# A delta-rule attention with two mixture stages on one core: zero rows, expert tiles, Gram blocks and the last routing batch rearranged

## The chip, the cores and the metric

The kernel runs on one core of a Trainium2 chip. The metric is the device time of one execution in microseconds (us); less is better.

## The reference

```python
def _attn_ref(q, k, v, beta):                 # q, k, v: 4 x 8 x 768 x 48
    k_n = k / (np.linalg.norm(k, axis=-1, keepdims=True) + 1e-06)
    for t in range(S):
        y[:, :, t] = np.einsum('bhd,bhde->bhe', q[:, :, t], state)
        v_old = np.einsum('bhde,bhd->bhe', state, kt)
        state = state + bt[:, :, :, None] * np.einsum('bhd,bhe->bhde', kt, vt - v_old)

def _moe_ref(x, w_gate, w_noise, noise, w1, w2):   # x: 3072 x 384, 8 experts, width 1024
    noisy_logits = x @ w_gate + np.log1p(np.exp(x @ w_noise)) * noise
    top2 = np.argpartition(-noisy_logits, 2, axis=1)[:, :2]
    # softmax over the two; out[row] += weight * (relu(x[row] @ w1[e]) @ w2[e])

def _moe2_ref(x, w_in, w_out):                # width 2048
    h = x @ w_in
    return (h * np.clip(h + 3.0, 0.0, 6.0) / 6.0) @ w_out
```

The output of each goes into the next.

## The kernel before

Four stages follow each other, each a block of its own: at a block's end every engine waits for all others.

**Attention (lines 118 to 849).** 768 steps are 12 chunks of 64 steps; the loop runs from chunk -4, since work on keys runs up to three chunks ahead. All 32 heads of a chunk lie in tiles of 128 partitions. For chunk x, TensorE (PE) forms the Gram matrices of its keys (`k_k`, three chunks ahead), ScalarE (ACT) copies them to `KK`, and the diagonal 16 x 16 blocks of them are inverted by `solve`: chunk 0 on VectorE (DVE), all others on GpSimd (POOL). The blocks have to change partitions, so they go through memory on SP's queue: `gram_out` writes the whole Gram image in two DMAs (L312), `gram_blocks_in` reads the blocks out of it in four (L318, pieces of 64 bytes), `inverse_out` (L323) and `inverse_half_in` (L279, eight DMAs) take the inverse back. `merge_gram` (L743) is the first that needs it, one turn of the loop later. SP does one turn in this order: Gram of c+3 out, its blocks in, inverse of c+2 out, and in.

**Routing inside attention.** After each chunk, `turn_y` and `logits` give the router's logits of its 256 rows (two row tiles of 128). In batches (chunks 0 to 6, 7 to 8, 9 to 10) DVE takes logits, `noisy_logits`, `best`, `best_index`, `picks`; PE's `batch_ranks` sums the picks; DVE's `ranks` and `slots_of` give each row its slot in its expert's region of `expert_in` (`xs`), and POOL scatters the rows there by indirect DMA. Batches 0 and 1 are done completely in attention. Of batch 2 (chunks 9 and 10) the picks are made in the last chunk (c = 11).

**The routing stage (lines 911 to 1113).** It ranks batch 2 (`rank_sums(TS, TA)`, then `ranks` and `slots_to_rows` on DVE), makes logits, picks and ranks of the last chunk's two row tiles (these are put in front of each region), and works out a table of tiles. POOL scatters 8 + 4 row tiles. As rows of an expert are worked on in tiles of 270, the last tile reads beyond the rows; SP writes 270 rows of zeros behind each of the eight experts' rows (L956), waits for all eight, for the table and for all scatters, and loads the first tile `xin` (L962).

**Experts (lines 1116 to 1353).** Here 24 tiles of 270 rows: load (`xin`, 90 partitions, three rows each), turn, up, relu, down, turn back, store to `expert_out` (`ys`). The load of tile T+2 is issued when `turn_x` of tile T+1 is done. POOL loads (L1152) and splits the weights of the next expert. The rest of the block is the same loop.

**Dense (lines 1356 to 1594).** POOL gathers the two expert rows of each token, DVE combines them, PE turns them and does two matmuls, six groups of 512 rows.

Of the kernel before, what the change touches and what calls it, by code (L numbers as in the profile page):

```python
# [117 lines left out]
def attention(nc, dims_of, q, k, v, beta, gate, noise, img_k, img_i, xs, ys, xall, ident, rt, region_rows, raw, raw0_loaded, first_weights, scattered):  # L118
# [19 lines left out]
    with ExitStack() as ctx:  # L138
# [42 lines left out]
        gx = sb("gx", [P, BP, DM])  # L181
        rt_bank = sb("rt_bank", [P, 2 * TA * E])
# [60 lines left out]
        picks_ready = sem("picks_ready")  # L243
        ranks_ready = sem("ranks_ready")
# [9 lines left out]
        def batch_at(c, off):  # L254
            for b, (lo, hi) in enumerate(BATCHES):
                if c == hi + off:
                    return b
            return None

# [49 lines left out]
        def _(sp):  # L309
            def gram_out(x):  # L310
                for half in range(2):
                    sp.dma_start(img_k[:, U * C * half:U * C * (half + 1)],  # L312
                                 KK[x % 3][rows(half), :, :].rearrange("p u t -> p (u t)")).then_inc(kk_out, 16)

            def gram_blocks_in(x):
                for blk in range(NBK):
                    pitch = img_k.shape[1]
                    sp.dma_start(Ain[x % 2][2 * U * blk:2 * U * blk + 2 * U, :, :],  # L318
                                 bass.AP(img_k.tensor, blk * (BK * pitch + BK), [[C, 2 * U], [pitch, BK], [1, BK]])
                                 ).then_inc(diag_in[x % 2], 16)  # L320
# [16 lines left out]
            for c in range(FIRST, NCH):  # L337
                x, y = c + 3, c + 2
                if there(x):
                    sp.wait_ge(kk_ready, BP * (x + 1))  # L340
                    wait(sp, diag_in[(x - 1) % 2], 16 * NBK * ((x + 1) // 2))
                    gram_out(x)
                if there(x):
                    wait(sp, solved, x - 1)
                    sp.wait_ge(kk_out, 32 * (x + 1))
# [86 lines left out]
        def _(act):  # L432
# [17 lines left out]
            for c in range(FIRST, NCH):  # L450
# [14 lines left out]
                if c >= 0:  # L465
                    copy_u(c, x0_mm, u0_ready)
                b = batch_at(c, 0)
                if b is not None:
# [5 lines left out]
                    nc.scalar.activation(t1, t2, ACT.Ln, bias=1.0).then_inc(ln_out, 1)  # L474
                if c >= 0:
                    copy_u(c, x1_mm, u_ready)
                if there(c + 3):
                    x = c + 3
                    wait(act, kk_out, 32 * (x - 2))
# [29 lines left out]
        def _(dve):  # L509
# [35 lines left out]

            for x in range(3):
# [5 lines left out]
            for c in range(FIRST, NCH):  # L552
                if c >= 0:
# [9 lines left out]
                    if c >= 1:  # L563
                        m = c - 1
                        dve.wait_ge(logits_mm, c)
                        V.tensor_copy(rt["lg"][:, BP * m:BP * m + BP, :].rearrange("p t e -> p (t e)"),
                                      banks[GB + 1][:, 0:BP * 2 * E]).then_inc(lg_ready, 1)
                        r = batch_at(c, 0)
                        if r is not None:
                            dve.wait_ge(lg_ready, c)  # L570
                            magnitude(nc, rt, E, BP * BATCHES[r][0], BP * BATCHES[r][1]).then_inc(exp_in, 1)
                    b = batch_at(c, 1)
                    if b is not None:
                        lo, hi = (BP * t for t in BATCHES[b])
                        at = BP * 2 * E
                        dve.wait_ge(ranks_mm, b + 1)
                        V.tensor_copy(rt_bank[:, 2 * lo * E:2 * hi * E], banks[GB + 1][:, at:at + 2 * (hi - lo) * E]).then_inc(ranks_ready, 1)
# [15 lines left out]
                b = batch_at(c, 1)  # L593
# [1077 lines left out]
```

## Time and profile before

| what | us |
|---|---|
| runs of the kernel | 1323.8, 1323.2, 1319.1; median 1323.2 |
| the profiled execution, its own time | 1320.03 |
| its span, first to last instruction | 1317.9 |
| attention | 0 to 346.6 |
| routing stage, to the first expert matmul | 346.9 to 387.3 |
| experts | 387.3 to 870.6 |
| from experts to the first dense matmul | 870.6 to 895.8 |
| dense | 895.8 to the end |

The table's bounds are starts of instructions in the timeline. In the rows below, a timeline line gives the start, the duration, the engine (SPq is SP's DMA queue), the line of the kernel, the operation, what it writes and reads, and in brackets how long the engine was idle and what released it. A merged line (x8) covers several instructions and the gaps between them. A line of windows gives bounds, length, busy us (and count) of PE, weight loads, DVE, ACT and POOL, PE's granted clock (1.00 is full), the busy share of the DMA engines and GB/s.

### The profile page before, as it was taken

How to read it: one execution, taken by the hardware profiler on the slowest of the kernel's cores; microseconds unless marked ns; L12 is line 12 of the kernel's file. 1: busy time of each engine (PE TensorE's matmuls, PEld its weight loads, DVE VectorE, ACT ScalarE, POOL GpSimd, SP SyncE). 2: the span in 40 equal slices, each digit the busy share in tenths (PEclk: the TensorE clock that was granted, in tenths of full speed). 3: DMA queues.
4: the chain of work that ended last, by engine and by line, in shares of the span. 5: the costliest groups of instructions: out<-in, count | busy, mean ns of one | idle time of the engine just before them, and what ended most of it. 6: DMA issues, size and time to landing. Idle time of an engine off the chain costs nothing. (4 is left out here: it accounts for less than half of the span.)

```text
span 1317.9 us, 34206 instructions
## 1 busy us (share of the span) xinstructions
PE 1208.4 (92%) x14720; PEld 1149.2 (87%) x14721; DVE 473.8 (36%) x1118; ACT 364.6 (28%) x754; POOL 425.4 (32%) x526
## 2 busy tenths in 40 slices
PE   4899999989629999999999999948999999999998
PEld 4898988888529999999999999947989898989897
DVE  5333333433542332332222322334343434333422
ACT  3122212321502222222222222232232323232322
POOL 3635335456417345270707153323101010100000
PEclk8889989898859999999999999978999999999999
DMA  5546446468463141413323231412011111110101
GB/s 167 106 102 152 108 94 154 87 204 282 132 211 121 51 140 32 146 44 128 95 83 119 70 127 44 146 49 72 24 41 32 36 36 36 36 36 0 24 0 24
DMA packets 121992, 118.37 MB, mean 90 GB/s; under 512 B 81079, under 2 KB 103109, under 8 KB 121509
## 3 DMA queue, kind: packets, MB, share of 16 engines
q1 hardware_dynamic: 103125, 57.30, 17.6%
q0 software_dynamic: 12624, 47.19, 10.5%
q10 hardware_dynamic: 6144, 12.39, 3.0%
q8 instruction: 82, 1.34, 0.4%
q14 instruction: 17, 0.14, 0.0%
HBM read 73.50 MB, written 43.35 MB: 89 GB/s over the span
## 5 line engine op out<-in xcount | busy, mean ns | idle before, releaser
L1267 DVE SCALAR_TENSOR_TENSOR hlo<-mbank,hhi 128x270 fp32r<-128x270 f32 x192 | 84.5, 440 | 321.0 <-ACT hhi L1210 321.0
L1330 PE MATMUL mbank<-hhi,whi 128*128 128x270 f32 x576 | 168.1, 292 | 0.0
L1210 ACT ACTIVATE hhi<-mbank 128x270 fp32r<-128x270 f32 x192 | 76.1, 396 | 326.3 <-PE mbank L1319 326.3
L1330 PE MATMUL mbank<-hlo,whi 128*128 128x270 f32 x576 | 165.8, 288 | 0.0
L1330 PE MATMUL mbank<-hhi,wlo 128*128 128x270 f32 x576 | 165.7, 288 | 0.0
L1146 POOL TENSOR_TENSOR whi<-raw,unit 128x6144 fp32r<-128x6144 f32 x8 | 83.4, 10423 | 248.0 <-PE mbank L1330 236.6
L1518 DVE SCALAR_TENSOR_TENSOR xall<-xall,mbank 128x512 f32<-128x512 f32 x96 | 66.1, 689 | 237.9 <-ACT xall L1454 237.9
L1454 ACT ACTIVATE xall<-mbank,three 128x512 f32<-128x512 f32 x96 | 66.1, 689 | 269.6 <-PE mbank L1553 269.6
L1416 POOL DMA_INDIRECT xall<-expert_out,slots x48 | 48.2, 1004 | 279.8 <-DVE xall L1477 228.0
L1567 PE MATMUL mbank<-whi,ghi 128*128 128x384 f32 x384 | 131.5, 342 | 0.1
L1567 PE MATMUL mbank<-whi,glo 128*128 128x384 f32 x384 | 129.8, 338 | 0.0
L1567 PE MATMUL mbank<-wlo,ghi 128*128 128x384 f32 x384 | 129.8, 338 | 0.0
L1319 PE MATMUL mbank<-xThi,whi 128*128 128x270 f32 x576 | 107.0, 295 | 6.0 <-issue 6.0
L1330 PEld LDWEIGHTS mbank<-hhi,wlo 128*128 128x128 f32 x576 | 109.4, 190 | 0.0
L1330 PEld LDWEIGHTS mbank<-hhi,whi 128*128 128x128 f32 x576 | 108.8, 189 | 0.0
L1330 PEld LDWEIGHTS mbank<-hlo,whi 128*128 128x128 f32 x576 | 108.7, 189 | 0.0
L1148 POOL TENSOR_TENSOR wlo<-raw,whi 128x6144 fp32r<-128x6144 f32 x8 | 107.4, 13424 | 0.7
L1319 PE MATMUL mbank<-xTlo,whi 128*128 128x270 f32 x576 | 105.0, 291 | 0.0
L1319 PE MATMUL mbank<-xThi,wlo 128*128 128x270 f32 x576 | 104.2, 290 | 0.0
L1319 PEld LDWEIGHTS mbank<-xThi,whi 128*128 128x128 f32 x576 | 85.4, 192 | 6.4 <-issue 6.4
L1553 PE MATMUL mbank<-zThi,whi 128*128 128x512 f32 x288 | 84.7, 403 | 1.3 <-DVE zTlo L1485 1.3
L1319 PEld LDWEIGHTS mbank<-xThi,wlo 128*128 128x128 f32 x576 | 85.4, 191 | 0.0
(236 smaller groups left out, 2163.1 us busy)
## 6 DMA issues: line engine op xcount, KB each, us to landing
raw<-in_moe_w POOLq DMA_DIRECT2D x14, 1536.0 KB, 9.1
xin<-expert_in SPq DMA_DIRECT2D x25, 405.0 KB, 3.7
expert_out<-yb SPq DMA_DIRECT2D x24, 405.0 KB, 3.2
gram_image<-KK SPq DMA_DIRECT2D x24, 256.0 KB, 3.5
inverse_blocks<-F SPq DMA_DIRECT2D x12, 512.0 KB, 4.6
qT<-in_q ACTq DMA_DIRECT2D x9, 512.0 KB, 6.5
out<-xall SPq DMA_DIRECT2D x48, 96.0 KB, 2.1
vin<-in_v ACTq DMA_DIRECT2D x10, 384.0 KB, 4.3
```

The costliest lines, as they stand in the source:

```text
L1146: nc.gpsimd.tensor_tensor(whi[par][:, :], raw[:, :], unit[:, 0:1].to_broadcast([P, WC]), ALU.mult).then_inc(hi_split, 1)
L1148: nc.gpsimd.tensor_tensor(wlo[par][:, :], raw[:, :], whi[par][:, :].bitcast(F32), ALU.subtract).then_inc(w_ready, 1)
L1210: nc.scalar.activation(hhi[:, f, :], bank[UB + b][:, 0:TE], ACT.Relu).then_inc(hhi_done[b], 1)
L1267: nc.vector.scalar_tensor_tensor(out=hlo[:, f, :], in0=bank[UB + b][:, 0:TE], scalar=0.0, in1=hhi[:, f, :].bitcast(F32), op0=ALU.max, op1= ...
L1319: last = nc.tensor.matmul(bank[UB + b][:, 0:TE], w[par][:, j * F + f * P:j * F + f * P + P], x[:, j, :], start=(n == 0), stop=(n == 3 * JD ...
L1330: last = nc.tensor.matmul(bank[YB + j][:, 0:TE], w[par][:, WH + f * DM + j * P:WH + f * DM + (j + 1) * P], h[:, f, :], start=(f == 0 and n ...
L1416: pool.indirect_dma_start(gy[:, r, x, :], None, ys, bass.IndirectOffsetOnAxis(ap=slots[x][:, t:t + 1], axis=0)).then_inc(gathered[r], 16)
L1454: nc.scalar.activation(tb[:, b, :], bank[b][:, :], ACT.Relu, bias=three[:, 0:1]).then_inc(relu_done[b], 1)
L1518: nc.vector.scalar_tensor_tensor(out=gf[:, b, :], in0=tb[:, b, :], scalar=6.0, in1=bank[b][:, :], op0=ALU.min, op1=ALU.mult).then_inc(g_dr ...
L1553: last = nc.tensor.matmul(bank[b][:, :], w[0][:, j * F2 + f * P:j * F2 + f * P + P], x[:, j, :], start=(k == 0), stop=(k == 3 * JD - 1))
L1567: last = nc.tensor.matmul(bank[4 + r][:, 0:DM], g[:, f % GR, r * P:(r + 1) * P], w[1][:, f * DM:(f + 1) * DM], start=(f == 0 and k == 0), ...
```

## The change

- Gram: each of the eight 16-row strips of `KK` (four blocks, two halves) goes out by a DMA of its own, only its diagonal blocks, in pieces of 64 bytes; the blocks come in by one DMA of 128 x 1 KB. Per turn SP issues 8 + 1 DMAs in place of 2 + 4.
- Routing batch 2: in the last chunk PE does the logits of chunk 10 ahead of `k_state`, DVE takes them first, and does noisy logits and picks between its two copies of `Un`; PE ranks after `k_k`'s place (`batch_ranks` behind the fill, ahead of `scores_u`), DVE does ranks and slots as its last work of the block. ACT gets one small Exp ahead of the last chunk, and does Exp and Ln ahead of its copy of `Un`. The routing stage loses the rank sums, ranks and slots of that batch; POOL scatters its eight row tiles without a wait.
- Zeros: only expert 0's are written in the routing stage; the other seven are written by SP at the start of the experts' block, ahead of the load of the second tile, which waits for them. The tile of zeros is 90 x 1152 (was 90 x 384, read three times).
- Tiles: a partition of a tile holds three rows that follow each other (one run of 4608 bytes; was three runs of 1536), for zeros, loads and stores.
- `yT` and `yb` lie in `xall`. At the experts' end ACT copies its part of the dense weights before it waits for the last store, and not after.

```diff
@@ attention
-            eng.wait_ge(diag_in[x % 2], 16 * NBK * (x // 2 + 1))
+            eng.wait_ge(diag_in[x % 2], 16 * (x // 2 + 1))
...
             def gram_out(x):
-                for half in range(2):
-                    sp.dma_start(img_k[:, U * C * half:U * C * (half + 1)],
-                                 KK[x % 3][rows(half), :, :].rearrange("p u t -> p (u t)")).then_inc(kk_out, 16)
+                for blk in range(NBK):
+                    for half in range(2):
+                        at = C * half + BK * blk
+                        sp.dma_start(bass.AP(img_k.tensor, (2 * blk + half) * U * BK * BK, [[BK, BK], [BK * BK, U], [1, BK]]),
+                                     KK[x % 3][at:at + BK, :, BK * blk:BK * blk + BK]).then_inc(kk_out, 16)
             def gram_blocks_in(x):
-                for blk in range(NBK):
-                    pitch = img_k.shape[1]
-                    sp.dma_start(Ain[x % 2][2 * U * blk:2 * U * blk + 2 * U, :, :],
-                                 bass.AP(img_k.tensor, blk * (BK * pitch + BK), [[C, 2 * U], [pitch, BK], [1, BK]])
-                                 ).then_inc(diag_in[x % 2], 16)
+                sp.dma_start(Ain[x % 2][:, :, :], img_k.rearrange("p (t s) -> p t s", t=BK)).then_inc(diag_in[x % 2], 16)
@@ attention, ACT
+                if c + 1 == BATCHES[LAST][1]:
+                    act.wait_ge(warm_set, 1)
+                    nc.scalar.activation(warm[:, :], warm[:, :], ACT.Exp)
@@ attention, DVE
             for c in range(FIRST, NCH):
+                if batch_at(c, 0) == LAST:
+                    logits_out(c)
...
                     V.tensor_copy(Un[:, H:U, :].rearrange("p u d -> p (u d)"), banks[XB + 1][:, 0:DM]).then_inc(u0_ready[1], 1)
+                if batch_at(c, 0) == LAST:
+                    noisy_of_batch(LAST)
+                    picks_of_batch(LAST)
...
+                if b == LAST:
+                    ranks_out(LAST)
+                    rows_of_batch(LAST)
@@ attention, PE
             for c in range(FIRST, NCH):
+                if batch_at(c, 0) == LAST:
+                    logits(c - 1)
                 if c >= 1:
                     k_state(c)
...
+                if batch_at(c, 0) == LAST:
+                    batch_ranks(LAST)
                 if c >= 0:
                     if c + 1 < NCH:
                         state(c)
                     scores_u(c)
@@ routing stage, SP
-                for e in range(E):
-                    row = sp.value_load(table[0:1, PAD + e:PAD + e + 1], min_val=0, max_val=E * region_rows - TE)
-                    sp.dma_start(xs[bass.ds(row, TE), :].rearrange("(r p) d -> p r d", p=PR),
-                                 zpad[:, :].unsqueeze(1).to_broadcast([PR, RE, DM])).then_inc(padded, 16)
-                sp.wait_ge(padded, 16 * E)
+                pad(sp, 0)
+                sp.wait_ge(padded, 16)
@@ routing stage, POOL
-                nc.gpsimd.memset(zpad[:, :], 0.0).then_inc(zpad_ready, 1)
+                nc.gpsimd.memset(zpad[:, :, :], 0.0).then_inc(zpad_ready, 1)
...
-                        pool.wait_ge(xslots_ready, 2 * b + x + 1)
+                        if b == 1:
+                            pool.wait_ge(xslots_ready, x + 1)
@@ routing stage, DVE
-                dve.wait_ge(ranks_done, 1)
-                src, last = ranks(nc, rt, E, TS, TA, bank[3], link)
-                link(last)
-                slots_to_rows(TS, TA, 0)
-                link(V.tensor_tensor(rt["carry"][:, :], rt["carry"][:, :], src[:, TA - TS - 1, :], ALU.add))
@@ experts, SP
                 total = number(sp, STA + E, E, MALL)
+                for e in range(1, E):
+                    pad(sp, e)
                 row = number(sp, ROW + 1, 0, E * region_rows - TE)
+                sp.wait_ge(padded, 16 * E)
                 sp.wait_ge(x_filled[JD - 1], 1)
                 load(row)
@@ experts, ACT, its end
                 act.wait_ge(raw_loaded, 16 * 2 * E)
+                nc.scalar.copy(whi[1][:, 0:WC // RD], raw[:, 0:WC // RD]).then_inc(wout_hi, 1)
                 act.wait_ge(y_stored, total * 16)
-                nc.scalar.copy(whi[1][:, 0:WC // RD], raw[:, 0:WC // RD]).then_inc(wout_hi, 1)
+                nc.scalar.copy(all_stored[:, :], unit[:, :])
```

## Rows read from the trace of the kernel before

**Rows 1.** Page, head and part 2: busy tenths in 40 slices of the span.
```profile
span 1317.9 us, 34206 instructions
...
PE   4899999989629999999999999948999999999998
```

**Rows 2.** Waits, 0 to 400: us in total, times, longest.
```profile
PE mbank L1289 <- DMA xin<-expert_in: 25.3, 1, 25.3
```

**Rows 3.** Timeline, SP queue, 250 to 480: start, us, line, tiles, count.
```profile
352.88 17.14 SPq L956 DMA_DIRECT2D expert_in<-zpad  x8
378.94 0.40 SPq L962 DMA_DIRECT2D xin<-expert_in  x1
384.45 23.77 SPq L1167 DMA_DIRECT2D xin<-expert_in  x2
```

**Rows 4.** Windows 347 to 403, then 380 to 395.
```profile
358.00:363.00 5.00, 0.00 (x0) 0.00 (x0) 4.31 (x27) 0.41 (x2) 3.78 (x5) 0.50 0.95 282
...
386.00:389.00 3.00, 1.68 (x7) 1.71 (x8) 2.46 (x10) 0.00 (x0) 0.00 (x0) 0.50 1.04 394
```

**Rows 5.** Timeline, all engines, 330 to 432: the routing stage.
```profile
346.93 0.41 POOL L966 MEMSET zpad<- 90x384 f32 x1 [9.09 <-POOLq L138]
...
350.81 0.98 POOL L974 DMA_INDIRECT expert_in<-xall,rt_xslot  x1 [3.32 <-DVE rt_xslot L115]
...
352.42 0.21 ACT L994 ACTIVATE rt_t<-rt_t 128x16 f32<-128x16 f32 x1 [0.51 <-DVE rt_t L56]
...
359.64 0.28 DVE L115 CAST rt_xslot<-rt_slotf 128x2 int32<-128x2 f32 x1
...
365.30 0.96 POOL L974 DMA_INDIRECT expert_in<-xall,rt_xslot  x1 [0.30 <-issue]
...
365.44 5.09 DVE L1016 TENSOR_TENSOR wlo<-raw,whi 128x1536 fp32r<-128x1536 f32 x3
...
382.65 1.61 PE L1289 MATMUL mbank<-ident,xin 90*128 90x90 f32 x9 [25.27 <-DMA xin<-expert_in]
```

**Rows 6.** Timeline, DVE, 300 to 347: ranks of batch 1, copy and picks in chunk 11.
```profile
325.26 0.17 DVE L94 COPY ra_tot<-rt_bank 128x32 f32<-128x32 f32 x1
...
328.24 0.17 DVE L115 CAST rt_xslot<-rt_slotf 128x4 int32<-128x4 f32 x1
...
342.88 0.56 DVE L584 COPY Un<-bank 128x384 f32<-128x384 f32 x1 [2.60 <-PE bank L679]
...
345.77 0.19 DVE L85 TENSOR_TENSOR rt_both<-rt_oh 128x32 f32<-128x32 f32 x1
```

**Rows 7.** Timeline, all engines, 330 to 432: end of the last chunk.
```profile
342.76 1.35 PE L769 MATMUL bank<-ident 128*128 128x96 f32 x10
...
346.16 0.48 ACT L490 COPY xall<-bank 128x384 f32<-128x384 f32 x1 [0.46 <-PE bank L699]
```

**Rows 8.** Timeline, 0 to 75: the first Gram's way out and back.
```profile
14.56 1.16 SPq L312 DMA_DIRECT2D gram_image<-KK  x2
...
23.62 0.42 DVE L290 TENSOR_TENSOR Ain<-Ain,bneg 128x256 f32<-128x256 f32 x1 [7.79 <-DMA Ain<-gram_image]
```

**Rows 9.** Timeline, SP queue, 40 to 250: one chunk's turn.
```profile
89.46 1.09 SPq L312 DMA_DIRECT2D gram_image<-KK  x2
94.32 2.87 SPq L318 DMA_DIRECT2D Ain<-gram_image  x4
...
102.32 5.59 SPq L279 DMA_DIRECT2D inv<-inverse_blocks  x8
```

**Rows 10.** Timeline, PE, 40 to 130 and 400 to 412: an inverse used; tile 2 turned.
```profile
114.92 2.07 PE L743 MATMUL bank<-inv,KK 64*64 64x32 f32 x64
...
406.79 0.86 PE L1289 MATMUL mbank<-ident,xin 90*128 90x90 f32 x9
```

**Rows 11.** DMA issues: queue, count, KB each, median us to landing.
```profile
inv<-inverse_blocks SPq DMA_DIRECT2D x46, 64.0 KB, 4.9
```

**Rows 12.** Timeline, 868 to 897: the copy behind the last store.
```profile
876.09 1.47 ACT L1226 CAST whi<-raw 128x1536 fp32r<-128x1536 f32 x1 [4.36 <-DMA expert_out<-yb]
```

More of the change, by code:

```diff
@@ L258, in batch_at @@
             return None
+        LAST = len(BATCHES) - 1
         def rows(half):
@@ L562, in _ @@
                             V.tensor_tensor(new, src, banks[XB + bp][:, 0:DM], ALU.subtract).then_inc(vp_ready, 1)
[L563 to L577, printed above, removed]
+                    if c >= 1 and batch_at(c, 0) != LAST:
+                        logits_out(c)
+                    if batch_at(c, 1) is not None:
+                        ranks_out(batch_at(c, 1))
                     dve.wait_ge(x0_mm, BP * c + 2)
                     V.tensor_copy(Un[:, H:U, :].rearrange("p u d -> p (u d)"), banks[XB + 1][:, 0:DM]).then_inc(u0_ready[1], 1)
+                if batch_at(c, 0) == LAST:
+                    noisy_of_batch(LAST)
+                    picks_of_batch(LAST)
                 if there(c + 4) and c > -2:
@@ L592, in _ @@
                             V.tensor_tensor(st, banks[XB + half][:, 0:DM], st, ALU.add).then_inc(s_ready, 1)
-                b = batch_at(c, 1)
-                if b is not None:
-                    lo, hi = (BP * t for t in BATCHES[b])
-                    dve.wait_ge(ranks_ready, b + 1)
-                    src, last = ranks(nc, rt, E, lo, hi, rt_bank[:, 2 * lo * E:2 * hi * E], rt_link)
-                    rt_link(last)
-                    rt_link(V.tensor_tensor(rt["carry"][:, :], rt["carry"][:, :], src[:, hi - lo - 1, :], ALU.add))
-                    for y in range(2):
-                        slots_of(nc, rt, E, lo, hi, rt["region"][:, :], rt[f"xslot{y}"], y, rt_link).then_inc(xslots_ready, 1)
-                        dve.wait_ge(xslots_ready, 2 * b + y + 1)
+                if batch_at(c, 1) is not None:
+                    rows_of_batch(batch_at(c, 1))
                 if there(c + 4) and c > -2:
@@ L631, in _ @@
                                     ).then_inc(t32_ready, 1)
-                if b is not None:
-                    best_index(nc, rt, lo, hi, rt_link)
-                    picks(nc, rt, E, lo, hi, rt_link).then_inc(picks_ready, 1)
+                if b is not None and b != LAST:
+                    picks_of_batch(b)
+                if b == LAST:
+                    ranks_out(LAST)
+                    rows_of_batch(LAST)
         @block.tensor
@@ L792, in batch_ranks @@
                 lo, hi = (BP * t for t in BATCHES[b])
-                pe.wait_ge(gx_ready, BP * (BATCHES[b][1] + 1))
+                pe.wait_ge(gx_ready, BP * min(BATCHES[b][1] + 1, NCH - 1))
+                wait(pe, lg_ready, BATCHES[b][1] if b == LAST else 0)
                 n = (hi - lo) * E
@@ L812, in _ @@
                     batch_ranks(batch_at(c, 1))
-                if c >= 1:
+                if c >= 1 and batch_at(c, 0) != LAST:
                     logits(c - 1)
@@ L908, in mixture, with pad @@
         w_ready = sem("w_ready")
+        padded = sem("padded")
         wout_hi = sem("wout_hi")
+        def pad(eng, e):
+            row = eng.value_load(table[0:1, PAD + e:PAD + e + 1], min_val=0, max_val=E * region_rows - TE)
+            eng.dma_start(xs[bass.ds(row, TE), :].rearrange("(p r) d -> p r d", p=PR), zpad[:, :, :]).then_inc(padded, 16)
         rt = dict(rt)
```

84 lines of the change are left out of this document (58 added, 26 removed).

## The prediction

> **What bounds the kernel now.** I read the page first. PE is busy nine tenths or more of the time in the expert and dense stages, and attention is nearly filled too; the one deep hole is at slices 11 and 12 [rows 1]. The change touches PE's own work nowhere in the two long stages, so it can only move holes: the routing stage, the start, the step from experts to dense, and whatever new hole it makes.
>
> The waits of the first 400 us name the big hole: PE sits 25.3 us until the first tile of rows has come [rows 2]. Then SP's queue: the eight writes of zeros take from 352.88 to 370.02, and the load goes out at 378.94, when the last of them has landed, 8.9 us after it was issued [rows 3]. The DMA engines are at 0.95 of their time then, moving 282 GB/s, while a stretch of plain weight loads reaches 394 [rows 4]. DVE has the table ready at 365.4, just ahead of its last splits, and POOL issues its last scatter at 365.30 [rows 5]. So the zeros, and nothing else, release the load: everything else is ready some 9 us earlier. That is the prize.
>
> **The part in the routing stage.** Seven of the eight writes leave, and the load then waits for the latest of three others. Each moves, because the last chunk gets longer.
>
> (a) End of attention. PE's rank sums of batch 2 come behind the fill that ends at 344.11 [rows 7]. For two small matmuls, the semaphores and a copy I take 0.8 us, an estimate between nothing and the 1.35 us of ten wider matmuls [rows 7]. Then DVE does ranks and slots, which for a batch of the same four row tiles took from 325.26 to 328.41, 3.15 us [rows 6]: it is done at 344.1 + 0.8 + 3.15 = 348.1, where before the block ended with ACT's copy at 346.64 [rows 7]. The block ends +1.5 us later; bounds +0.7 to +2.5. The picks ahead of it take DVE from the end of its copy of `Un`, 342.88 + 0.56, to 345.96, 2.5 us [rows 6]. They now stand ahead of that copy, where DVE sat idle for 2.60 us [rows 6]; they just fit, and the second copy is not waited for until the fill ends. If they did not fit, each microsecond over would be one more here. The logits that move ahead of `k_state` were on PE's path one step later anyway, so they cost nothing; the same holds for ACT's extra Exp, since ACT waits for PE there.
>
> (b) The chain of DVE in the routing stage loses the 3.3 us for which POOL had waited [rows 5], but not all of that is won: ACT came free only at 352.42 - 0.51 = 351.91 for its Exp [rows 5], behind a weight split. So the chain can start only 0.5 us earlier against the block's start: +1.5 - 0.5 = +1.0 in time. The slots of the last rows are there at 359.92 + 1.0 = 360.9, the table at 366.4, DVE's last split ends at 370.53 + 1.0 = 371.5.
>
> (c) POOL: its tile of zeros is three times as long, 1.2 us in place of 0.41 [rows 5] (three times at most), so its first scatter starts at 350.81 - 3.32 + 1.5 + 0.8 = 349.8. One scatter goes out each 1.32 us ((365.30 - 350.81) / 11, [rows 5]), eight take until 360.4, the next waits for its slots until 361, and the last starts at 365.0.
>
> (d) The load. No row shows how long a scatter takes to land. From below I take 3.7 us, the first tile's own load (378.94 to 382.65, [rows 3, 5]); from above 8.9, the last zeros' under full engines [rows 3]. I take 3.7, since the traffic beside it falls from 5.6 MB (8 x 0.41 for zeros, 12 x 0.2 for scatters) to 2.8 MB over about the same time. So the load goes out at 368.7 and the tile is there at 372.4. The block itself ends with DVE at 371.5. PE's turn moves from 382.65 to 372.4: **-10.2 us**. Bounds: -5 (scatters land after 8.9) and -11 (the block's end alone counts).
>
> **The part behind it: zeros that have moved.** In the experts' block SP does the seven writes from 372.4 on, each with a table read ahead; eight took 17.14 us, 2.14 each [rows 3]. With one read ahead, the last is issued at 372.4 + 1 + 15 = 388.4. POOL's weight loads (3.1 MB) run at the same time. All bytes together, 3.1 + 2.9 = 6.0 MB, take 15 us at 394 GB/s and 21 us at 282 [rows 4], so they are through between 388 and 395. The last zeros have landed 3.7 to 8.9 us after their issue, 392 to 397, and behind them on SP stands the load of the second tile, another 3.7: 396 to 401. PE turns that tile at 406.79 [rows 10], now 396.6. So this wait takes **+1 us**, bounds 0 and +5. If the cover (the first tile's 20 us on PE) were gone, the whole 24 us would lie open.
>
> **The Gram's way.** At the start nothing hides it. From the first DMA at 14.56 to DVE's solve at 23.62 it takes 9.06 us [rows 8]. Out: two issues (1.16 us) become eight. For one issue the rows give 0.58 [rows 8] and 0.70 (5.59 / 8, [rows 9]), so the last goes out 3.5 to 4.5 us later than now; in: four issues (2.87 us, [rows 9]) become one, 2 us less, and its landing has no small pieces queued ahead of it. I take **+0.7 us**, bounds -1 and +3. The two sides meet in what a write in pieces of 64 bytes costs, and no row shows one.
>
> In the loop the same trade lies beside PE's work. Gram out starts at 89.46, blocks in at 94.32, inverse in at 102.32 to 107.91 [rows 9], which lands a median 4.9 us later [rows 11], at 112.8; PE uses it at 114.92 [rows 10]. That is 2.1 us of slack, the same in three of eleven chunks (1, 3 and 7); the others have 3 to 16. The balance per turn is +3.5 for the issues, -2.4 for blocks in (2.87 to 0.5), and less in front of the inverse's own write: about +1 at most, inside the slack. Cost 0; bounds 0 and the rival below.
>
> **Experts to dense.** ACT's 1.47 us copy stood behind the last store's landing at 876.09 [rows 12]. It goes ahead of it, into 4.36 us of idle; a copy of one element takes its place, 0.2 us as an estimate. **-1.3 us**, bounds -1.0 and -1.5. Runs of 4608 bytes for 1536 in loads and stores: hidden by 20 us of PE a tile, 0; `yT` and `yb` in `xall` change no time.
>
> **The sum.** -10.2 + 1.0 + 0.7 - 1.3 = -9.8 us. The profiled execution took 1320.03 (span 1317.9 [rows 1] and 2.1 around it), so 1310.2; the median of the runs shown is 1323.2, 3.2 above it, and with the same step I predict 1323.2 - 9.8 = **1313.4**.
>
> **Rivals.** A, the second tile comes late: the zeros' last landing, the 8.9 us of a loaded queue, is 397 or later, with a third more per write than 2.14 it is 402, the load 406, and PE stands still for 9 us. For it: one queue, 6 MB, the same kind of writes as before. Against it: DMA share at the weight loads leaves 394 GB/s. Typical price +5 on the sum: 1318. Chance 0.17.
>
> B, the first load is not released by what I say: scatters land late (8.9 us), or the table read takes its time: PE turns at 377.6. 1318.5. For it: no row shows a scatter's landing. Against: half of the traffic is gone. Chance 0.10. With it goes the case that the zeros were no cover of their own: then the load goes out barely earlier, 1322.
>
> C, slower: the Gram's 2048 pieces of 64 bytes go into memory slowly. The place is the turn of SP in each chunk; it decides when the way grows by over the 2.1 us of slack. The read side moves 4096 pieces per inverse in about 8 to 10 us (5.59 of issue and 4.9, [rows 9, 11]); were writes twice as dear a piece, 2048 would take that, some 7 us more than now. Then three chunks give 5, four more 3 to 5, the others less, together 27: 1323.2 - 9.8 + 27 = 1340. Even at +4.5 us per turn the gain is eaten. Against it: the old Gram wrote 512 KB a turn, the new one 128. Chance 0.06.
>
> For C there is a rule. The Trainium skill, DMA: Bandwidth & Descriptors, section Specifications, has 512 bytes as the least transfer at line rate, and says that below it the DMA does a read-modify-write. No write to memory in this trace is below 512 bytes, so no run here shows it yet. By that rule the outcome would be C's; without it, +0.7.
>
> D, the edits of attention hold something up (picks between the copies of `Un`, logits first), 3 to 8 us: 1317 to 1321. Chance 0.06.
>
> **How the numbers follow.** The forecast (1310 to 1316) has 0.61. It gives "faster by over 0.5%" (below 1316.6; about what a measurement of this kernel can tell from no change) nearly all of it; A, B and D give 0.15 there and 0.18 to the middle; C gives 0.05 of slower. So 0.76, 0.19, 0.05. The range for 8 in 10 goes from 1308.5 (the low bounds of the start and of the load together) to 1319 (A and B at their typical price).
>
> **What would show it.** In the profile after: the wait of PE's first turn down from 25.3 to about 14; the first load out at 368 to 370; one write of zeros in the routing stage and seven behind 373; PE's idle ahead of the second turn 0 to 5 us (A if more); attention ending at 348.4 (+1.5, and +0.7 of the start); DVE's first solve near 24.3; no wait of PE for inverse blocks (C if there is one); ACT's copy ahead of the last store's landing. I am wrong if the first tile's turn is not between 371 and 378, or if the start moves by over 3 us.

## The result and the profile after

The changed kernel takes 1301.4 us (median of three runs, 1298.8 to 1301.4) and the kernel before, beside it, 1323.5 (four runs). The ratio is 0.9834, with a 95% interval of 0.9804 to 0.9863: 22 us faster. Forecast were 9.8, and the time lies below the range. Throughout the document ratios and medians leave out the runs that took over 1.5% longer than the fastest of the same kernel, so here a fourth run of the changed kernel, at a mean clock of 0.55.

| us, from one profiled execution each | before | after | after minus before | forecast |
|---|---|---|---|---|
| start to POOL's zeros (attention) | 346.9 | 339.4 | -7.5 | +2.2 |
| from there to the turn of the first tile | 35.7 | 23.9 | -11.9 | -12.4 |
| first tile's turn to the first expert matmul | 4.7 | 4.8 | +0.1 | 0 |
| experts and the step to dense | 508.5 | 506.2 | -2.3 | -0.3 |
| dense | 422.1 | 422.7 | +0.6 | 0 |
| span | 1317.9 | 1296.9 | -21.0 | -9.8 |

All rows but the first came within 2 us of the forecast. The first missed by 9.7 us, nearly all of the error. (The forecast's 348.4 for the end of attention holds its +1.5 alone; with the start's +0.7, as in the table, it would be 349.1. The -12.4 is the -10.2 of the tile's turn, less the +1.5 and +0.7 that attention was to grow.)

The head of the page, PE's and the DMA engines' slices, and what was moved [rows 1]:

```profile
span 1296.9 us, 34250 instructions
...
PE   4899999989569999999999999939999999999998
...
DMA  4445345368364132331314141431111101110101
...
HBM read 73.50 MB, written 38.63 MB: 86 GB/s over the span
```

The hole at slices 11 and 12 is smaller and has its low point one slice earlier. 38.63 MB are written to HBM; before it was 43.35. The 4.7 MB less are the full Gram image, twelve times 512 KB, against 128.

The waits of PE from 360 to 420 (what waits, for what: us in total, times, longest), [rows 2]:

```profile
PE mbank L1325 <- PEq L956: 13.8, 1, 13.8
PE mbank L1355 <- issue: 3.2, 1, 3.2
PE mbank L1325 <- DMA xin<-expert_in: 0.8, 1, 0.8
```

The wait ahead of the first turn falls from 25.3 us to 13.8, and its releaser is no longer the load. PEq L956 is the step into the next block, which waits for DVE's last splits. They end at 362.64, and the tile landed at 362.55: the two nearly tie. The second tile is waited for, 0.8 us. The routing stage in time order (start, duration, engine and line, operation, in brackets the idle time and its releaser), [rows 5 to 7]:

```profile
338.71 0.17 DVE L115 CAST rt_xslot<-rt_slotf 128x4 int32<-128x4 f32 x1
...
339.40 1.06 POOL L1003 MEMSET zpad<- 90x1152 f32 x1 [9.00 <-POOLq L138]
...
340.75 0.98 POOL L1012 DMA_INDIRECT expert_in<-xall,rt_xslot  x1 [0.16 <-issue]
...
356.15 0.96 POOL L1012 DMA_INDIRECT expert_in<-xall,rt_xslot  x1 [0.30 <-issue]
...
357.55 5.09 DVE L1054 TENSOR_TENSOR wlo<-raw,whi 128x1536 fp32r<-128x1536 f32 x3
...
363.25 1.58 PE L1325 MATMUL mbank<-ident,xin 90*128 90x90 f32 x9 [13.75 <-PEq L956]
```

POOL's first scatter waits for nothing now. The last one is issued at 356.15. SP's queue from 330 to 480 [rows 3]:

```profile
341.56 0.43 SPq L951 DMA_DIRECT2D expert_in<-zpad  x1
358.87 0.42 SPq L999 DMA_DIRECT2D xin<-expert_in  x1
364.66 9.44 SPq L951 DMA_DIRECT2D expert_in<-zpad  x7
383.67 5.24 SPq L1199 DMA_DIRECT2D xin<-expert_in  x2
```

One write of zeros stands in the stage. The load goes out at 358.87, so the last scatter landed within 2.7 us of its issue. The seven writes take 9.44 us, 1.35 each, where eight took 2.14 each [rows 3].

SP's queue at the start and in one turn of the loop [rows 8, 9], and DVE's first solve:

```profile
14.66 3.77 SPq L318 DMA_DIRECT2D gram_blocks<-KK  x8
21.21 0.34 SPq L322 DMA_DIRECT2D Ain<-gram_blocks  x1
...
86.33 6.54 SPq L318 DMA_DIRECT2D gram_blocks<-KK  x8
94.17 0.34 SPq L322 DMA_DIRECT2D Ain<-gram_blocks  x1
...
99.98 4.97 SPq L283 DMA_DIRECT2D inv<-inverse_blocks  x8
```
```profile
23.29 0.43 DVE L294 TENSOR_TENSOR Ain<-Ain,bneg 128x256 f32<-128x256 f32 x1 [7.35 <-DMA Ain<-gram_blocks]
```

The way out and back takes 8.63 us at the start, where it took 9.06. In the loop a turn's eight writes cost 6.54 us of SP's queue in place of 1.09 [rows 9], and yet the loop is shorter. From the first Gram write to the inverse's reads it is 13.65 us (86.33 to 99.98), where it was 12.86. Its traffic by queue and by transfer, 70 to 330 (KB each, median us to landing), [rows 11]:

```profile
q1 hardware_dynamic: 65989, 17.26, 30.7%
...
inverse_blocks<-F SPq DMA_DIRECT2D x9, 512.0 KB, 3.9
...
inv<-inverse_blocks SPq DMA_DIRECT2D x40, 64.0 KB, 4.0
...
gram_blocks<-KK SPq DMA_DIRECT2D x64, 16.0 KB, 2.0
Ain<-gram_blocks SPq DMA_DIRECT2D x8, 128.0 KB, 2.9
```

The same of before:

```profile
q1 hardware_dynamic: 65656, 20.56, 36.7%
inverse_blocks<-F SPq DMA_DIRECT2D x9, 512.0 KB, 5.0
gram_image<-KK SPq DMA_DIRECT2D x16, 256.0 KB, 3.4
```

Here q1 is the queue of SP's and ACT's DMAs. The packets are as many, but the queue's share of the DMA engines falls from 36.7 to 30.7%, and the inverse's transfers land 1 us sooner. The writes in 64-byte pieces land in 2.0 us.

Of the 7.5 us that attention lost, 0.3 lie ahead of DVE's first solve, 3.3 between it and the `k_state` of chunk 1, and 4.3 in the loop from there to the `k_state` of chunk 11 (256.7 us for 261.0); the last chunk got 0.3 longer. No wait of PE explains them. Ahead of the loop the granted clock differs: from 24 to 72 us it is 0.89 where it was 0.79. In the loop it is 0.93 in both of these profiles. That leads to the theory that the runs had to test.

**Theory L (load).** In the loop PE is slowed by what the DMA engines carry, though PE waits for none of it. The Gram's new form carries less.

**Rivals.** *W*: SP's chain is shorter somewhere, and a wait has gone. *K*: TensorE's clock was higher by chance or by the edits of the last chunk, and the time follows the clock. *P*: the picks and logits of the last chunk gained more than counted.

The recorded expectations have letters of their own: their T is L here, their L is K (the clock), G and R stand for the Gram part and the routing batch, and O and S for the order and the length of what SP's queue does in a turn.

### The profile page after: what moved, and what is told of

Read it like the earlier page. It is cut to its first block and busy times, and to the rows that moved or that the text cites. A ratio compares the mean times of both kernels' runs of the same rounds, so it can differ in the third digit from the quotient of the medians.

```text
span 1296.9 us, 34250 instructions
## 1 busy us (share of the span) xinstructions
PE 1202.4 (93%) x14720; PEld 1144.3 (88%) x14721; DVE 475.4 (37%) x1120; ACT 365.1 (28%) x756; POOL 427.6 (33%) x526
## 3 DMA queue, kind: packets, MB, share of 16 engines
HBM read 73.50 MB, written 38.63 MB: 86 GB/s over the span
## 6 DMA issues: line engine op xcount, KB each, us to landing
raw<-in_moe_w POOLq DMA_DIRECT2D x14, 1536.0 KB, 10.6
```

## The experiments

Ratios are to the kernel before, with their 95% interval. "Attention" is the time up to POOL's zeros in the run's profile.

**Each part alone.** e1 is the kernel before with the new `gram_out` and `gram_blocks_in`; e2 has the new zeros, the runs of three rows, and `yT` and `yb` in `xall`; e3 the last chunk's new order; e4 is the changed kernel with the old Gram. ACT's earlier copy at the experts' end is in none of e1 to e3.

```diff
@@ e4, on the changed kernel (e1: the reverse, on the kernel before)
-                        sp.dma_start(bass.AP(img_k.tensor, (2 * blk + half) * U * BK * BK, [[BK, BK], [BK * BK, U], [1, BK]]),
-                                     KK[x % 3][at:at + BK, :, BK * blk:BK * blk + BK]).then_inc(kk_out, 16)
+                    sp.dma_start(img_k[:, U * C * half:U * C * (half + 1)],
+                                 KK[x % 3][rows(half), :, :].rearrange("p u t -> p (u t)")).then_inc(kk_out, 16)
```

> The kernel before with the Gram part of the change alone (eight strips of blocks out, one read back). The changed kernel reached the last chunk's solve 9.1 us earlier, where 0.7 later was forecast. Theory G (the Gram part shortens attention): 7 to 9 us faster than before, 1314 to 1316, with the routing stage as it was (25 us wait for the first tile). Theory R (the routing batch's new place does it): within 1.5 us of before, 1322 to 1325. Theory L (it is the clock: where the half-speed stretches of TensorE fall, which any shift of a few tenths of a us near the start redraws): attention moves by some us without any wait being shorter, and the half-speed time with TensorE at work falls or grows with it, at half a us per us.

> The kernel before with the zeros part alone (seven of eight writes of zeros behind the first load, three rows to a partition, yT and yb in xall). The prediction's own step, without the longer last chunk: the load waits for POOL's scatters, whose last still starts at 365.3, so the first tile is turned near 372.7: -10 us, and +1 for the second tile: 1314. If scatters land late (rival B): -5, 1318. Theories G and R: attention as before. Theory L: attention may move either way, with the half-speed time.

> The kernel before with the routing batch's new place alone (logits of chunk 10 first, picks, ranks and slots in the last chunk; old Gram, all eight zeros in front of the load, old copy). Attention's end 1.5 us later; the zeros can start about 1 us earlier (their rows are known at the block's start), and they still release the load: -1 to +1 us, 1322 to 1324. Theory R: attention 7 to 9 us shorter, 1315. Theory G: attention unchanged but for that 1.5.

> The changed kernel with the old Gram DMAs (two out, four in). Theory G: it loses the gain of attention, 1309 to 1311. Theory R: it keeps it, 1300 to 1302. Theory L: in between, by the half-speed time that this run happens to have.

| run | ratio | attention | to the first turn | experts and step | dense |
|---|---|---|---|---|---|
| before | 1 | 346.9 | 35.7 | 508.5 | 422.1 |
| e1, Gram alone | 0.9916 (0.9887 to 0.9945) | 333.4 | 35.4 | 508.7 | 422.2 |
| e2, zeros alone | 0.9937 (0.9905 to 0.9969) | 353.5 | 24.7 | 508.2 | 421.6 |
| e3, last chunk alone | 0.9988 (0.9961 to 1.0014) | 345.3 | 30.4 | 508.3 | 421.9 |
| e4, all but the Gram | 0.9945 (0.9908 to 0.9981) | 352.4 | 23.5 | 507.5 | 422.9 |

The Gram alone gives 0.84%, 11 us, where +0.7 us was forecast. In its profile attention is 13.5 us shorter and no other stage differs by more than 0.3. Without it the changed kernel is back at 0.9945. The product of the three parts is 0.9842, the whole measured 0.9834: the parts add up, within their intervals. e3 can't be told from no change, so P has fallen. The zeros and the last chunk each shorten the routing stage, by 11.0 and 5.3 us; with both it is 23.5 us, so beside the new zeros the chunk's edits add 1.2. In e3 the zeros start 1.5 us behind the block's start, where they start 6.0 behind it in the kernel before; but its last chunk took 18.6 us for 13.7, at a clock of 0.72 in that stretch.

**Load put back behind the new Gram.** e6 is e1 with the old 512 KB image also written, from SP, and read by nobody. e7 is e1 with the blocks placed as before, so that they come in as four reads in 64-byte pieces.

```diff
@@ e6, on e1: behind gram_blocks_in
+                    for half in range(2):
+                        sp.dma_start(img_x[:, U * C * half:U * C * (half + 1)],
+                                     KK[x % 3][rows(half), :, :].rearrange("p u t -> p (u t)")).then_inc(image_out, 16)
@@ e7, on e1
-                sp.dma_start(Ain[x % 2][:, :, :], img_k.rearrange("p (t s) -> p t s", t=BK)).then_inc(diag_in[x % 2], 16)
+                for blk in range(NBK):
+                    sp.dma_start(Ain[x % 2][2 * U * blk:2 * U * blk + 2 * U, :, :],
+                                 bass.AP(img_k.tensor, blk * 2 * U * BK * C, [[BK * C, 2 * U], [C, BK], [1, BK]])
+                                 ).then_inc(diag_in[x % 2], 16)
```

> The Gram part alone, and beside it the old image is still written: after the blocks are read back, SP issues the two old DMAs (512 KB a turn) into a memory tensor of their own that nobody reads and nobody waits for within three turns. The Gram part alone had a ratio of 0.9916 to before. Theory T (the traffic of the old image is what cost: it holds up other transfers and TensorE's own instruction fetch): the gain is gone, ratio 0.998 to 1.001, with granted clock near 0.949. Theory O (the order: small pieces are no longer read, or the blocks' way on SP is shorter): the gain stays, ratio 0.990 to 0.994.

> The Gram part alone, with the blocks' rows 64 floats apart in memory, so that they go out in eight DMAs of 64-byte pieces and also come back in four DMAs of 64-byte pieces (2048 more small pieces a turn; no image). Theory T (the image's 512 KB): the gain stays, 0.990 to 0.994. Theory O (reading in small pieces is what cost): gone, 0.998 to 1.001. If both count: between.

e6: 1.0027 (0.9986 to 1.0068), attention 352.5. e7: 1.0008 (0.9981 to 1.0034), attention 350.2. Each gives the whole gain of e1 back (of e7's, 2.7 us lie at the start, where DVE's first solve is at 26.01 and not 23.28). So neither step alone gains anything that can be measured: the image gone with the small reads kept, or the small reads gone with the image kept. Both runs use SP's queue, so W was not out yet.

**The clock.** e5 and e8 are the changed kernel with fills, matmuls that nobody reads, where PE stands idle (e8 at the start alone); e9 has fewer of them, fitted to the holes, since those of e5 and e8 overran: the first `k_state` of the loop starts at 75.56 in e8 and 68.66 without. a1 is the changed kernel once more, beside e9.

```diff
@@ e8 (e9: fill(44, ...), and short rows ahead of the first tile's turn and in the step to dense)
+                if c == -1:
+                    fill(88, YB + 1, True)
```

> The changed kernel with that fill, and dummy matmuls also at the routing stage's end (60), behind the last expert tile (28) and around the first turns of the dense stage (69), where TensorE is idle and then works its first 3 to 7 us at half speed. Theory L: the half-speed work of 3.3 us at the first tile and of 6.6 us at the dense stage goes, 1.7 and 3.3 us, with the start's 1.5 together 5 to 6.5 us less than the changed kernel: ratio to before 0.978 to 0.980. If the fills come into the way of the turns: 0.983 to 0.986.

> The changed kernel with 88 more of its dummy matmuls ahead of the third Gram, where TensorE is idle from 21 to 34 us while VectorE solves the first chunk. Theory L (the clock's level is set by what TensorE did before, idle lowers it): no half-speed stretch from 28 to 37, 1.5 to 2 us less, ratio to before 0.981 to 0.982 where the changed kernel has 0.983. If the half-speed stretches of the loop hang on the first one, more: 0.975. If the fill comes into the way: 1 to 2 us more.

> The changed kernel with dummy matmuls in TensorE's four idle stretches again, their number cut to fit (44 at the start, 44 in the routing stage, 14 behind the last tile, 24 and 3 times 3 at the first turns of dense): one takes 0.27 us, so the 88 of e8 ran for 24 us and held TensorE 7 us too long. Theory L (idle lowers the clock, and work then starts at half speed): 4 to 6 us less than the changed kernel, granted clock 0.97. If the fills' own instructions cost as much as the clock gives back: within 1 us.

> The changed kernel itself, beside the others on one chip, with more runs than the first three. If the first ratio was a fair draw: 0.983. If the sum of parts measured so far holds (Gram 0.9916, zeros 0.9937, batch 0.9988, copy 0.999): 0.983 too. If it was a lucky draw of half-speed stretches: 0.986 to 0.989.

| run | ratio | median us | mean clock of these runs |
|---|---|---|---|
| e5, long fills | 0.9945 (0.9910 to 0.9981) | 1311.5 | 0.977 |
| e8, start alone | 0.9960 (0.9930 to 0.9991) | 1313.6 | 0.962 |
| e9, fitted | 0.9890 (0.9836 to 0.9945) | 1300.9 | 0.969 |
| a1, the changed kernel | 0.9863 (0.9809 to 0.9916) | 1301.1 | 0.958 |

e9 has the higher clock and the same time as a1. Its clock from 24 us to the loop is 0.96, where a1 has 0.82, and yet its first `k_state` of the loop comes only 0.5 us earlier (70.06 for 70.51). So a higher mean clock is not by itself a gain, and K falls in its simple form, in which the mean clock alone sets the time. The clock within the loop is another matter (below).

**Load alone, with nobody waiting.** The changed kernel, with a DMA in eleven turns of the loop into a tile that nothing reads, on ACT's queue, so that SP's is untouched. e10 reads 512 KB in long runs, e11 2048 pieces of 64 bytes.

```diff
@@ e10 (e11: the source is q[c] in 2048 pieces of 16 elements)
+                if 0 <= c < NCH - 1:
+                    wait(act, spare_in, 16 * c)
+                    act.dma_start(spare[:, :, :], q[c]).then_inc(spare_in, 16)
```

> The changed kernel with one more DMA a turn of attention (11 in all), 512 KB from memory into a spare tile, issued by ScalarE's queue; nobody reads it, SP's queue is as it was. Theory T (the DMA engines' load itself costs, as it holds up TensorE's instruction packets and with them the clock): 8 to 15 us more than the changed kernel, with a granted clock lower by 0.003 to 0.006 and about 0.8 to 1.3 us a turn. Theory S (the length of SP's turn with the Gram in it is what costs): no more than 2 us.

> The same with 2048 pieces of 64 bytes (128 KB) a turn in place of 512 KB in large ones. Theory T with its cost per piece: as e7 measured against e1, 8 to 15 us more than the changed kernel. If bytes alone count: 2 to 4 us. Theory S: no more than 2 us.

e10: 1.0011 (0.9983 to 1.0040), 1319.0 us, attention 355.1. e11: 0.9980 (0.9948 to 1.0011), 1314.4 us, attention 364.0. Against a1 that is 18 and 13 us, or 1.6 and 1.2 us a turn, for transfers that nothing in the turn needs. PE's waits for ACT in the loop are 0.8 us in e11's profile and nothing in e10's and a1's, so it is not that ACT issues them. The windows from 70 to 330 (bounds, length, busy us and count of PE, weight loads, DVE, ACT, POOL, the granted clock, DMA share, GB/s), first of the kernel before:

```profile
70.00:330.00 260.00, 238.65 (x7125) 229.70 (x7122) 95.60 (x281) 64.50 (x125) 122.66 (x332) 0.93 0.57 149
```

e1:

```profile
70.00:330.00 260.00, 240.71 (x7499) 230.67 (x7500) 97.53 (x288) 69.50 (x134) 129.20 (x338) 0.98 0.53 143
```

a1:

```profile
70.00:330.00 260.00, 239.04 (x7318) 230.09 (x7311) 96.27 (x285) 68.22 (x132) 128.58 (x338) 0.95 0.53 142
```

e10:

```profile
70.00:330.00 260.00, 234.54 (x6908) 225.74 (x6904) 90.26 (x261) 62.71 (x121) 121.21 (x330) 0.91 0.58 154
```

e11:

```profile
70.00:330.00 260.00, 235.93 (x6823) 228.23 (x6815) 90.09 (x261) 62.76 (x121) 115.08 (x324) 0.88 0.59 128
```

In the same 260 us PE gets through 7499 and 7318 matmuls at a DMA share of 0.53, and 6908 and 6823 at 0.58 and 0.59. Bytes are not the measure: e11 moves the fewest. What PE waits for in e10 there, its longest three groups:

```profile
PE bank L694 <- issue: 7.5, 4, 2.2
PE bank L717 <- issue: 5.0, 3, 2.4
PE bank L737 <- issue: 3.0, 2, 2.5
```

And in a1:

```profile
PE bank L686 <- issue: 4.0, 3, 1.6
PE bank L729 <- issue: 3.6, 3, 2.2
PE bank L709 <- issue: 2.6, 3, 1.8
```

"issue" is a stall with no releaser. Not one wait of PE in this stretch is for a DMA, in the kernels before and after, a1, e1, e6, e10, e11 or n1: that ends W. The stalls of the loop sum up to 22.1 us in e10 and 16.7 in a1; of those over 1 us e10 has eight (15.3 us), e11 nine (15.2) and a1 four (7.1).

**Less load still.** The kernel clears 3.3 MB behind the rows of `expert_out` in the last turns of the loop. n1 is the changed kernel with these zeros written in the experts' block, behind the second tile's load; n2 is n1 with fills.

```diff
@@ n1, attention, SP (nine writes from zpad follow in the experts' block)
-                if c >= 9:
-                    for n in range(TAILS):
-                        at = TAIL[0] + P * (TAILS * (c - 9) + n)
-                        if at < TAIL[1]:
-                            sp.wait_ge(zero_made, 1)
-                            sp.dma_start(ys[at:at + P, :], zero[:, :]).then_inc(tail_cleared, 16)
```

> The changed kernel, with the 3.3 MB of zeros behind the experts' output rows no longer written in the last three turns of attention (17 DMAs) but in the experts' block behind the second tile's load (9 DMAs). Nobody in attention waits for them. Theory T: load taken away where 512 KB a turn cost 1.6 us when added: 2 to 5 us less than the changed kernel, ratio 0.982 to 0.985 beside a1's 0.9863, attention shorter. If added load had cost only by its place on ScalarE's queue or in a full turn: no difference. A new wait of the third tile for SP would show as idle of TensorE near 405.

> The same with the fitted dummy matmuls of e9 at the start, behind the last tile and at the first turns of dense (none in the routing stage). If e9's better clock is worth its time: 2 to 4 us less than n1. As e9 came out even with the changed kernel: within 1.5 us of n1.

n1: 0.9799 (0.9761 to 0.9838), 1296.9 us beside 1323.5. It is the fastest version, ahead of both kernels; its interval overlaps with those of the changed kernel, so that it is faster than the changed kernel is likely, not shown. n2: 0.9867 (0.9819 to 0.9915), 1306.9. Its fills are those of e9 but for the routing stage's, and e9's cost nothing that could be measured. The loop, in which n2 and n1 are the same program, took 263.8 us for 254.6 in their profiles.

**How the loop's time goes with the clock.** One profile of each run: the loop from chunk 1's `k_state` to chunk 11's, the granted clock and DMA share in it, and PE's stalls without a releaser.

| run | loop us | clock | DMA share | stalls |
|---|---|---|---|---|
| e1 | 248.6 | 0.98 | 0.54 | 16.1 |
| e9, n1, a1 | 253.3, 254.6, 255.1 | 0.95, 0.96, 0.95 | 0.55, 0.49, 0.53 | 15.0, 16.4, 16.7 |
| e3 | 255.5 | 0.95 | 0.60 | 15.2 |
| after | 256.8 | 0.93 | 0.53 | 15.4 |
| e8 | 260.0 | 0.92 | 0.54 | 14.8 |
| before | 261.0 | 0.93 | 0.57 | 16.6 |
| e7, e5, n2 | 263.1, 263.7, 263.8 | 0.92, 0.93, 0.92 | 0.53, 0.54, 0.51 | 17.4, 17.0, 17.2 |
| e6, e4, e2 | 265.4, 266.1, 266.4 | 0.90, 0.92, 0.92 | 0.57, 0.57, 0.57 | 19.5, 19.3, 20.7 |
| e10, e11 | 270.2, 275.3 | 0.91, 0.88 | 0.58, 0.60 | 22.1, 19.5 |

Take from each loop's time the part lost to the clock, its length times (1 - clock): 18 us for the kernel before, 5 for e1, 13 for a1, 24 for e10, 33 for e11. What is left is 239 to 246 us in all sixteen. So most of what the loops differ by is half-speed time. In e1 the stalls are hardly fewer than before (16.1 us and 16.6), and its gain is in the clock alone:

```profile
PEclk8889989898859999999999999978999999999999
PEclk8899999999669999999999999968999999999999
```

These are the tenths of the granted clock in 40 slices of the span, of the kernel before and of e1. With the DMA share the loop's time goes only in the main. e3 has the old traffic and a short loop, e5 and n2 little traffic and a long one. One profile of a kernel is one draw, and some are far from their median (e3's took 1312.3 us, its median is 1318.8; e11's 1324.7 for 1314.4; e5's was among its slowest), so the verdict on L rests on the timed ratios. Their mean clocks say the same: 0.956 for e1 beside 0.949 for the kernel before on the same chip, 0.958 for a1 beside 0.947 for e10 and 0.949 for e11.

**Where the stalls come from.** The trace settles this in part. Queue q8 of the DMA engines carries packets of instructions, 16 KB each; in the changed kernel from 70 to 330 us:

```profile
q8 instruction: 57, 0.93, 1.6%
```

The 0.93 MB are 64 bytes for each of the 7246 matmuls and 7248 weight loads that PE did there, so these are PE's instructions. In the sixteen profiles PE has 155 stalls of over 0.6 us without a releaser between 70 and 330 us, and 153 of them end 2.1 to 3.7 us behind the start of such a packet. A moment drawn at random does so in 34 of 100 cases. These packets are also late: they start 5.7 us (median) behind the one ahead of them, and 6.9 us where the stall is over 1.2 us, while the median of all is 4.2. And the DMA engines are full ahead of them: in the 3 us before, their share is 0.97 in the median, ahead of the other packets 0.37. Two such stretches of the changed kernel, whose packets start at 172.97 and 200.57 and whose stalls end at 175.55 and 203.05:

```profile
170.00:173.00 3.00, 3.00 (x73) 2.97 (x73) 0.24 (x2) 1.94 (x4) 2.37 (x9) 1.00 1.08 250
197.60:200.60 3.00, 3.00 (x79) 2.97 (x81) 0.19 (x1) 1.75 (x3) 2.37 (x9) 1.00 1.11 261
```

So a transfer that nobody waits for can hold up PE's instructions. This is read from the traces; no run moved these packets alone.

**From a stall to half speed.** In the changed kernel's loop the five half-speed stretches begin 0.4 to 1.3 us behind a stall of 1.25 to 2.24 us. Four of these stalls have no releaser, one is a wait for DVE. The first:

```profile
77.39 2.12 PE L686 MATMUL bank<-St,qT 64*64 64x48 f32 x46 [1.68 <-issue]
```
```profile
70.00:76.00 6.00, 5.72 (x126) 5.51 (x126) 2.02 (x5) 2.69 (x5) 4.90 (x16) 1.00 1.04 252
...
79.00:84.00 5.00, 5.00 (x116) 4.79 (x116) 0.56 (x1) 0.48 (x1) 3.75 (x15) 0.50 0.01 3
```

The DMA engines are full from 70 to 76 (1.04), PE stalls for 1.68 us up to 77.39, and from 79 to 84 its clock is 0.50, the 1.2 GHz level, with PE busy all the time and the DMA engines idle. So a stall seems to be paid twice: once itself, and once in the slow matmuls behind it. That the stall brings the slow stretch on is read from such sequences, not tested by a run, and it is not every long stall: e1 has four of over 1 us in its loop (6.3 us), and lost 5 us to the clock; the kernel before has five (10.6 us), and lost 18.

## Why the prediction was wrong

**The step that failed** is in the Gram's part, "In the loop the same trade lies beside PE's work" with "Cost 0; bounds 0 and the rival below". It weighed only SP's chain against PE's next use of the inverse. There it was right: no PE wait for inverse blocks came, the eight issues (5.45 us more than the two, where +3.5 was estimated) hid, and the way to the inverse's reads grew by 0.8 us, inside "about +1 at most". But it took what hides from PE's waits to be free for PE, and it excluded a gain without a reason from the rows. The same step stands ahead of it in general terms: the change "can only move holes". The gain of e1 is in no hole: it is 11 us, nearly 1 us a turn, with as much stall as before and the clock in the loop at 0.98 for 0.93. e10 and e11 show that transfers nobody waits for cost PE 1.6 and 1.2 us a turn. The profile before had the signs: the clock's tenths above, at 8 in six of the first ten slices, 16.6 us of stalls in the loop that no semaphore explains, and 20.56 MB through SP's and ACT's queue from 70 to 330 us. The lower bound of this step should have been below zero.

**The start**, +0.7 with bounds -1 and +3, was -0.4 (8.63 for 9.06): inside the bounds, with the sign wrong. Eight issues took 3.77 us, 2.6 more than two, where 3.5 to 4.5 was estimated; the landing of the one large read made up for them.

**The end of attention**, +1.5: from the chunk's first matmuls on `Vp` (L696, before L666) to the block's end it took 10.89 us for 9.33, +1.56. The picks fit between the copies. Attention as a whole still ended at 339.4 and not 348.4, by what was gained between the first solve and the loop (3.3 us; 1.7 in a1) and in the loop (4.3 us; 5.9 in a1).

**The routing stage**, from block start to the tile's turn, was to take 24.0 us (372.4 - 348.4); it took 23.9. That it fits to 0.1 us is partly luck. I took 3.7 us for the last scatter's landing; it had landed within 2.7, and the tile was there 23.2 us behind the block's start. DVE's splits ended 0.1 us later still, and the step into the next block, for which the sum had nothing, took another 0.6. Rival B has fallen. The tile's turn at 363.25 is outside the 371 to 378 that I gave as the bounds of being right, because attention was shorter.

**The second tile**: +1 us forecast, 0.8 measured, with a different sum behind it. The seven writes took 9.44 us and not 15, while the DMA engines were at 0.93 of their time, but they landed later behind their issue than the 3.7 to 8.9 us that I gave (a median of 9.5). Rival A has fallen.

**Experts to dense**: the copy by ACT stands ahead of the last store's landing, and the wait for that store is followed by a copy of 0.19 us, in the lines

```profile
851.34 1.47 ACT L1260 CAST whi<-raw 128x1536 fp32r<-128x1536 f32 x1
...
855.76 0.19 ACT L1262 COPY all_stored<-unit 128x1 f32<-128x1 f32 x1 [2.95 <-DMA expert_out<-xall]
```

1.47 - 0.19 = 1.3 us, as forecast. The block as a whole gained 2.3 - 0.3 = 2.0 us more than the sum had. Some of it is the first tile's start: PE ran at half speed for 3.3 us there, where it was 5.7 after the longer hole. The rest was not traced, and most of it may be a draw: a1, the same kernel, has 507.5 in this row where the profile after has 506.2, and the kernels without the change in these stages have 507.4 to 508.7.

**Rival C** (slower, through 64-byte writes) has fallen: eight times 256 pieces landed in a median of 2.0 us each, 16 KB at a time. The rule named there, from the Trainium skill, DMA: Bandwidth & Descriptors, section Specifications, of a read-modify-write below 512 bytes, may hold, but no run here shows a cost of it: e1, which has these writes and nothing else of the change, is 11 us faster. **Rival D** has fallen with e3 (0.9988). C's price was also added up short: three chunks at 5 us and four at 3 to 5 make 27 to 35 before the others.

**The range.** Its low end, 1308.5, was to follow from the low bounds of the start and of the load together. These give 1313.4 - 1.7 - 0.8 = 1310.9; the range was wider than its reason, and the 1301.4 still lies below it.

**What is shown, and what stays open.** That the Gram's DMAs bring the 11 us is shown, by e1 and by e4, which takes them out. That it is by their load is borne out by every run that puts traffic back: e6 and e7 on SP's queue, e10 and e11 on another, each 0.9 to 1.5% slower than the kernel that it was built on. One way from load to PE is seen, in the late instruction packets; but e1's stalls sum up to hardly less than before, so that way does not account for its gain by itself. A rival is left in part. n2 is 10 us slower than n1, and e8 and e5 are 13 and 11 us slower than a1 by their ratios, and none of them adds traffic. Of e5's and e8's loss at most 7 us are the overrun at the start. So edits outside the loop can also change how the half-speed stretches fall in it, and some of each single difference may be that. The step from stalls to half-speed time is not tested, nor is it known why e7, at a DMA share of 0.53, gains nothing, or why n2's loop is long.

## What to carry to other kernels

A transfer that nobody waits for isn't free beside an engine that is busy nine tenths of the time. When an edit removes traffic from such a stage, let the bound on its cost reach below zero, and price it by a run with the same traffic added, unread, on another queue. Where the time of a stage moves with no change in its waits, read its granted clock, its stalls without a releaser, and the start times of the instruction packets before its semaphores. And filling holes to lift the mean clock is no gain by itself: here it raised the clock from 0.958 to 0.969 and left the time as it was.

## What the runs showed of the hardware

- 512 KB of extra reads, or 2048 extra pieces of 64 bytes, in each 25 us turn cost PE 1.6 and 1.2 us a turn, with no wait for a DMA (e10, e11).
- Of 155 stalls of PE without a releaser, 153 ended 2.1 to 3.7 us behind the start of a 16 KB packet of its instructions. These packets came late, behind DMA engines at 0.97 of their time (median).
- Over 34 runs of the kernel before, the times from 1314 to 1335 us went with the mean granted clock, 0.960 to 0.938: 0.90 us for each 0.001 (correlation -0.88). The spread of its runs is in the main a spread of half-speed time.
- SP issued a write of zeros behind a table read each 1.35 us in 4608-byte runs, with the DMA engines at 0.93 of their time (364.6 to 374 us), and each 2.14 us in 1536-byte runs, with them at 0.89 (352.9 to 370 us of the kernel before). So it is not their load that makes the difference; what does was not tested.
- An indirect write of 128 rows landed within 2.7 us of its issue, with the DMA engines at 0.38 of their time meanwhile (356.1 to 358.9 us).
